# Attention retrieval as one fp32 matmul on unsplit operands, with the memory matrix in two halves

**Profiler page.** How to read it: one execution, slowest core, us unless ns; L and a number is a source line. 1 busy time by engine, 2 the same in 40 slices (tenths; PEclk the granted TensorE clock), 3 DMA queues, 4 the chain that set the end, 5 groups by cost and what they waited for, 6 DMA issues and landing times.

```text
span 1101.4 us, 19943 instructions
## 1 busy us (share of the span) xinstructions
PE 1088.4 (99%) x6752; PEld 991.2 (90%) x6752; DVE 802.6 (73%) x1402; ACT 496.2 (45%) x1127; POOL 515.1 (47%) x546
## 2 busy tenths in 40 slices
PE   7999999999999999999999999999999999999999
PEld 5888999999997899899899898999999998998997
DVE  7999775557778888776767768667676677767664
ACT  5998765667775233433333333233233232333331
POOL 7899682215358425343443525425343353424420
PEclk9999999999999999999999999999999999999999
DMA  5443001011111110210201101110111101102002
GB/s 123 102 109 91 21 1 59 1 65 51 40 39 40 39 58 20 58 58 21 76 19 57 45 32 57 38 57 19 57 57 38 57 19 57 57 19 62 16 2 86
DMA packets 67706, 52.94 MB, mean 48 GB/s; under 512 B 32576, under 2 KB 56384, under 8 KB 67648
## 3 DMA queue, kind: packets, MB, share of 16 engines
q1 hardware_dynamic: 66448, 51.93, 15.7%
q10 hardware_dynamic: 1200, 0.27, 0.1%
HBM read 49.83 MB, written 2.36 MB: 47 GB/s over the span
## 4 chain that ended last, share of the span: by engine, by line
PE 93%; DVE 2%; issue 1%; ACT 1%; POOL 1%; SPq 1%; DMA 0%; POOLq 0%; ACTq 0%; DVEq 0%
PE ps_y L1838 39%; PE ps_h L1838 29%; PE ps_g L1838 14%; PE ps_o L1838 4%; PE ps_p L1883 2%; PE ps_s L1857 2%; PE ps_s L1838 1%; PE ps_y L2124 0%; DVE zl L1275 0%; ACT h_work L1080 0%; PE ps_t L1810 0%; PE ps_t L1822 0%; DVE h L1510 0%; ACT h_work L1078 0%; DMA raw<-in_moe_w_in_dram 0%
## 5 line engine op out<-in xcount | busy, mean ns | idle before, releaser
L771 POOL TENSOR_TENSOR h<-u,p 128x256 f32<-128x256 f32 (+1 forms) x72 | 64.2, 892 | 439.5 <-DVE u L1476 439.5
L1499 DVE SCALAR_TENSOR_TENSOR zl<-h,zh 128x256 fp32r<-128x256 f32 (+1 forms) x256 | 203.7, 813 | 6.6 <-ACT zh L1063 6.6
L1838 PE MATMUL ps_y<-w2c_h,zh 128*128 128x512 f32 x512 | 199.8, 390 | 0.0
L1838 PE MATMUL ps_y<-w2c_l,zh 128*128 128x512 f32 x512 | 199.2, 389 | 0.0
L1838 PE MATMUL ps_y<-w2c_h,zl 128*128 128x512 f32 x512 | 198.9, 388 | 0.0
L1063 ACT ACTIVATE zh<-h 128x256 fp32r<-128x256 f32 (+1 forms) x256 | 106.9, 441 | 134.0 <-POOL h L771 58.9
L865 ACT ACTIVATE s<-ps_h 128x256 f32<-128x256 f32 (+1 forms) x72 | 29.4, 408 | 291.0 <-PE ps_h L1838 291.0
L764 POOL TENSOR_TENSOR w1c_l<-ws,w1c_h 128x1024 fp32r<-128x1024 f32 x36 | 104.8, 2912 | 53.2 <-ACT w1c_h L865 53.2
L1838 PEld LDWEIGHTS ps_y<-w2c_h,zl 128*128 128x128 f32 x512 | 96.1, 188 | 20.1
L1838 PEld LDWEIGHTS ps_y<-w2c_h,zh 128*128 128x128 f32 x512 | 96.2, 188 | 19.0
L1838 PEld LDWEIGHTS ps_y<-w2c_l,zh 128*128 128x128 f32 x512 | 96.2, 188 | 18.4
(11 more groups left out here) (330 smaller groups left out, 3042.3 us busy)
## 6 DMA issues: line engine op xcount, KB each, us to landing
rc<-in_moe_w_dram SPq DMA_DIRECT2D x64, 512.0 KB, 3.6
q_nat<-in_q_dram SPq DMA_DIRECT2D x16, 128.0 KB, 2.5
v_nat<-in_v_dram SPq DMA_DIRECT2D x16, 128.0 KB, 2.4
raw<-in_moe_w_in_dram SPq DMA_DIRECT2D x8, 256.0 KB, 3.3
raw<-in_moe_w_out_dram SPq DMA_DIRECT2D x8, 256.0 KB, 3.5
rc<-in_moe_w_in_dram SPq DMA_DIRECT2D x4, 512.0 KB, 5.6
rc<-in_moe_w_out_dram SPq DMA_DIRECT2D x4, 512.0 KB, 4.2
out_dram<-acc SPq DMA_DIRECT2D x8, 256.0 KB, 2.0
```

The source lines that it names most:

```text
L771: pool.tensor_tensor(h22[:, 0:n], u3[:, 0:n], p5[:, 0:n], ALU.add).then_inc(h22_done, 1)
L1499: dve.scalar_tensor_tensor(out=z_place(u, quarter, 1), in0=rows[:, 0:n], scalar=0.0, in1=z_place(u, quarter, 0).bitcast(F32), op0=ALU.max, ...
L1838: last = pe.matmul(dst, a[x], b[y], start=start and i == 0, stop=stop and i == 2)
```

**Starting point.**

| what | value |
| --- | --- |
| time, median of 3 runs | 1104.39 us (1104.32 to 1105.17) |
| span of the profiled execution | 1101.4 us |
| PE busy | 1088.4 us (99%) |
| DVE busy | 802.6 us (73%) |
| ACT busy | 496.2 us (45%) |
| POOL busy | 515.1 us (47%) |
| chain of waits that ended last | PE 93%, DVE 2%, issue 1%, ACT 1%, POOL 1%, SPq 1% |

**Task.**

```python
def _attn_ref(q, k, v, M_prev, z_prev, beta):
    scale = 1.0 / np.sqrt(D)
    scores = scale * np.matmul(q, k.transpose(0, 1, 3, 2))
    scores = np.where(causal, -1e9, scores)
    a = softmax(scores)
    local = np.matmul(a, v)
    q_p = phi(q)                     # elu(q) + 1
    mem_ret = np.einsum('bhsd,bhde->bhse', q_p, M_prev)
    mem_norm = np.einsum('bhsd,bhd->bhs', q_p, z_prev)[..., None] + 1e-06
    g = 1.0 / (1.0 + np.exp(-beta))[None, :, None, None]
    return g * mem_ret / mem_norm + (1 - g) * local
# then: x = h @ w_in; softplus; @ w_out; then 8 experts weighted by a Sinkhorn matrix
```

**Patch.** The low half of phi(q) transposed (`qpl`) and the halves of the memory matrix are no longer made. `memory` is one fp32 matmul a group, on `mem32` and `qp`. The last 64 values, which shared a tile with the memory matrix, get a tile of their own (`vt_nat`, `vth`, `vtl`). `mem32` has two halves, and pair n loads into half n mod 2; from the third pair on SyncE waits, before this load, for the output of the pair that last used the half. The waits of TensorE on the splits are counted anew.

```diff
--- before.py
+++ after.py
@@ -46,15 +46,15 @@
 DVE_STEPS = [
     ("max", 2), ("parts", -1), ("item", 0), ("sum", 1), ("max", 3), ("phi", 1), ("parts", 0), ("sum", 2),
     ("item", 1), ("max", 4), ("phi", 3), ("parts", 1), ("sum", 3), ("item", 2), ("max", 5), ("x", -1), ("parts", 2),
-    ("parts", 3), ("keep", 0), ("sum", 4), ("item", 3), ("parts", 4), ("parts", 5), ("max", 6), ("item", 4),
+    ("parts", 3), ("keep", 0), ("sum", 4), ("parts", 4), ("parts", 5), ("max", 6), 
     ("x", 0), ("sum", 5), ("parts", 6),
 ]
 DVE_FIRST = [
     ("half", 0), ("gate", 0), ("half", 1), ("phi0", 1), ("max", 0), ("first", 0), ("max", 1), ("first", 1),
-    ("phi0", 3), ("max", 2), ("first", 2), ("keep0", 0), ("sum", 0), ("max", 3), ("sum", 1), ("first", 3),
-    ("max", 4), ("first", 4), ("sum", 2), ("phi", 1), ("parts", 0), ("item", 0), ("parts", 1), ("parts", 2),
+    ("phi0", 3), ("max", 2), ("first", 2), ("keep0", 0), ("sum", 0), ("max", 3), ("sum", 1), 
+    ("max", 4), ("sum", 2), ("phi", 1), ("parts", 0), ("item", 0), ("parts", 1), ("parts", 2),
     ("sum", 3), ("keep", 0), ("item", 1), ("phi", 3), ("parts", 3), ("item", 2), ("sum", 4), ("parts", 4),
-    ("max", 5), ("parts", 5), ("item", 3), ("max", 6), ("x", 0), ("item", 4), ("sum", 5), ("parts", 6),
+    ("max", 5), ("parts", 5), ("max", 6), ("x", 0), ("sum", 5), ("parts", 6),
 ]
 POOL_STEPS = [
     ("eps", 1), ("norm", 1), ("norm", 2), ("norm", 3), ("eps", 2), ("phi", 2), ("eps", 3), ("norm", 4), ("norm", 5),
@@ -153,9 +153,10 @@
         vh, o = at_("vh", o, [P, 2, NT, 3, D], F32R)
         vl, o = at_("vl", o, [P, 2, NT, 3, D], F32R)
 
-        mem_nat, o = at_("mem_nat", o, [P, 2, P])
-        mem_h, o = at_("mem_h", o, [P, 2, 2, P], F32R)
-        mem_l, o = at_("mem_l", o, [P, 2, 2, P], F32R)
+        mem32, o = at_("mem32", o, [P, 2, P])
+        vt_nat, o = at_("vt_nat", o, [P, P])
+        vth, o = at_("vth", o, [P, 2, P], F32R)
+        vtl, o = at_("vtl", o, [P, 2, P], F32R)
         z_nat, o = at_("z_nat", o, [P, 2, P])
         phi_e, o = at_("phi_e", o, [P, NJ, P])
         phi_w, o = at_("phi_w", o, [P, NJ, P])
@@ -165,8 +166,7 @@
         qtl, o = at_("qtl", o, [P, 2, 2, QB], F32R)
         kh, o = at_("kh", o, [P, 2, S], F32R)
         kl, o = at_("kl", o, [P, 2, S], F32R)
-        qph, o = at_("qph", o, [P, 2, S], F32R)
-        qpl, o = at_("qpl", o, [P, 2, S], F32R)
+        qp, o = at_("qp", o, [P, 2, S])
         mask, _ = at_("mask", o, [P, P])
         prob, o = at_("prob", o, [P, POFF[8] + NJ * P])
         pth, ptl = [], []
@@ -520,7 +520,7 @@
                                  src[bass.ds(2 * pair + h, 1), 0:NT * P, :].rearrange("o (j p) d -> p (o j) d", p=P))                        .then_inc(done, 16)
                 if dst is v_nat:
                     for h in range(2):
-                        sp.dma_start(mem_nat[h * QB:(h + 1) * QB, 1, h * D:(h + 1) * D],
+                        sp.dma_start(vt_nat[h * QB:(h + 1) * QB, h * D:(h + 1) * D],
                                      both[h:h + 1, NT * P:S, :].rearrange("o p d -> p (o d)")).then_inc(done, 16)
                 else:
                     sp.dma_start(dst[0:TAIL, NT, :].rearrange("p (h d) -> p h d", h=2),
@@ -554,8 +554,10 @@
                 else:
                     sp.wait_ge(nat_zeroed, 1)
                 load_heads(v_nat, v3, pair, ld_v)
+                if pair > 1:
+                    sp.wait_ge(o_ready, G * pair + 2)
                 for h in range(2):
-                    sp.dma_start(mem_nat[h * D:(h + 1) * D, 0, h * D:(h + 1) * D],
+                    sp.dma_start(mem32[h * D:(h + 1) * D, pair % 2, h * D:(h + 1) * D],
                                  m3[bass.ds(2 * place_of(pair) + h, 1), :, :].rearrange("o p d -> p (o d)")).then_inc(ld_m, 16)
                 if pair:
                     sp.wait_ge(ld_w1, 16 * pair)
@@ -617,7 +619,8 @@
             pool.memset(k_nat[TAIL:P, NT, :], 0.0).then_inc(pool_seq, 1)
 
             pool.wait_ge(pool_seq, 1)
-            pool.memset(mem_nat[:, :, :], 0.0).then_inc(nat_zeroed, 1)
+            pool.memset(mem32[:, :, :], 0.0)
+            pool.memset(vt_nat[:, :], 0.0).then_inc(nat_zeroed, 1)
             pool.memset(ident[:, :], 0.0).then_inc(pool_seq, 1)
             pool.wait_ge(pool_seq, 2)
             pool.affine_select(out=ident[:, :], in_=ident[:, :], compare_op=ALU.not_equal, fill=1.0, base=0,
@@ -665,15 +668,13 @@
 
                     pool.wait_ge(o_ready, G * pair + 2)
                     pool.wait_ge(ld_v, 64 * pair + 64)
-                    pool.wait_ge(ld_m, 32 * pair + 32)
                     settled()
                     pool.tensor_scalar(vh[:, half, :, 0::2, :], v_nat[:, :, :].rearrange("p j (h d) -> p j h d", h=2),
                                        1.0, 0.0, ALU.mult, ALU.add).then_inc(v_split, 1)
-                    pool.tensor_scalar(mem_h[:, half, :, :], mem_nat[:, :, :], 1.0, 0.0, ALU.mult, ALU.add)\
-                        .then_inc(v_split, 1)
+                    pool.tensor_scalar(vth[:, half, :], vt_nat[:, :], 1.0, 0.0, ALU.mult, ALU.add).then_inc(v_split, 1)
                 elif part == 1:
                     pool.wait_ge(v_split, 4 * pair + 4 + 2)
-                    pool.tensor_tensor(mem_l[:, half, :, :], mem_nat[:, :, :], mem_h[:, half, :, :].bitcast(F32),
+                    pool.tensor_tensor(vtl[:, half, :], vt_nat[:, :], vth[:, half, :].bitcast(F32),
                                        ALU.subtract).then_inc(v_split, 1)
                 else:
                     pool.tensor_tensor(vl[:, half, :, 0::2, :], v_nat[:, :, :].rearrange("p j (h d) -> p j h d", h=2),
@@ -882,9 +883,9 @@
                     last = copy(kh[:, half, NT * P:S], bank[:, P:P + TAIL])
                 elif item == 3:
                     act.wait_ge(o_ready, G * pair + 2)
-                    last = copy(qph[:, half, 0:NT * P], bank[:, :])
-                else:
-                    last = copy(qph[:, half, NT * P:S], bank[:, 0:TAIL])
+                    last = copy(qp[:, half, 0:NT * P], bank[:, :])
+                else:
+                    last = copy(qp[:, half, NT * P:S], bank[:, 0:TAIL])
                 last.then_inc(t_hi, 1)
 
             def prep_half_hi(item):
@@ -1256,7 +1257,7 @@
 
         @block.vector
         def _(dve):
-            for s_, n_ in ((t_lo, 5), (phi_done, 1), (phi_nrm, 4), (s_max, NS), (s_inv, NS), (p_lo, NB8),
+            for s_, n_ in ((t_lo, 3), (phi_done, 1), (phi_nrm, 4), (s_max, NS), (s_inv, NS), (p_lo, NB8),
                            (o_lo, G), (h_read, 2), (y_drained, KT)):
                 dve.sem_inc(s_, n_)
 
@@ -1285,10 +1286,6 @@
                                                     op1=ALU.subtract)
                 elif item == 1:
                     last = less(kl[:, half, c0:NT * P], bank[:, c0:NT * P], kh[:, half, c0:NT * P])
-                elif item == 3:
-                    last = less(qpl[:, half, 0:NT * P], bank[:, :], qph[:, half, 0:NT * P])
-                elif item == 4:
-                    last = less(qpl[:, half, NT * P:S], bank[:, 0:TAIL], qph[:, half, NT * P:S])
                 else:
                     for h in range(2):
                         r = rows_of(h)
@@ -1797,8 +1794,11 @@
             def prep(item, pair, half):
 
                 bank = prep_bank(item, pair)
-                if not (isinstance(pair, int) and pair == 0 and item < 3):
-                    pe.wait_ge(t_lo, 5 * pair + item + 5)
+                if item in (0, 4):
+                    if item or not isinstance(pair, int) or pair:
+                        pe.wait_ge(t_hi, 5 * pair + item + 5)
+                elif item == 3 or not isinstance(pair, int) or pair:
+                    pe.wait_ge(t_lo, 3 * pair + item + 3)
                 if isinstance(pair, int) and pair == 0 and item < 3:
                     if item == 2:
                         pe.wait_ge(f_lo, 1)
@@ -1844,7 +1844,7 @@
                 if isinstance(pair, int) and pair == 0 and t < 2:
                     pe.wait_ge(f_lo, 2)
                 else:
-                    pe.wait_ge(t_lo, 5 * pair + (8 if t == NS - 1 else 7))
+                    pe.wait_ge(t_lo, 3 * pair + (6 if t == NS - 1 else 5))
 
                 pe.wait_ge(s_exp, 9 * pair + (8, 9, 11, 13, 15)[t])
                 bank = score_banks(t, half).start
@@ -1873,7 +1873,7 @@
             def probs(b, pair, half):
                 blocks, j0, j1 = PART[b]
                 if isinstance(pair, int) and pair == 0 and b == 0:
-                    pe.wait_ge(t_lo, 8)
+                    pe.wait_ge(t_lo, 6)
                 pe.wait_ge(s_norm, 9 * pair + 9 + blocks[-1] + 1)
                 pe.wait_ge(p_lo, NB8 * pair + NB8 + b - 1)
                 at_ = 0
@@ -1889,16 +1889,16 @@
                 if isinstance(pair, int) and pair == 0 and g == 0:
                     pe.wait_ge(zeroed, 1)
                 pe.wait_ge(o_lo, G * pair + g + G)
-                pe.wait_ge(t_lo, 5 * pair + 10)
```

(11 more changed lines are left out.)

**Forecast.** The prediction took TensorE to bound attention and summed 1104.4 - 1.6 (retrieval) - 0.7 (VectorE) + 6 (stalls in five pairs) = 1108.1 us. It predicted 1108.0 us, range 1102.8 to 1113.0.

**After the run.** Slower: a run takes 1.1% more time than it did.

| | before | after |
| --- | --- | --- |
| median | 1104.78 us (4 runs, 1104.32 to 1106.63) | 1117.33 us (4 runs, 1113.48 to 1120.62) |
| ratio | | 1.011, 95% interval 1.0084 to 1.0137 |
| span of the profiled execution | 1101.4 us | 1117.2 us (that run took 1119.17 us) |

The change made the kernel slower by about 12.5 us, and its runs lie seven microseconds apart. The profiled run was the second slowest of the four, which is why the span grew by more than the median. The stretch of attention that TensorE filled without a gap before now reads as follows, in the view of busy time by stretches; its last three columns are the granted TensorE clock, the share of the DMA engines and GB/s.

The account below looks back on a forecast made before the run.

Parts of the forecast that it names:

- The mechanism and its place: In SyncE's in-order load queue, memory matrix, weights and z stand before keys and queries; last query load 71.65 to 74.3.
- The stall of a pair: At TensorE's query transposes: queries arrive at 76.5, wanted at 75.50; 1.2 us with contention, five pairs, 6 us.
- 2.2 us to land: Last query load of a pair: time taken to land after its move to about 74.3, so arriving at 76.5.
- 0.2 for contention: Query loads against the 512 KB of weights issued just before: raises the stall from 1.0 to 1.2 us.
- The savings: In attention: 1.6 us from the retrieval on TensorE and 0.7 us from VectorE work, taken off 1104.4 us.
- the shorter retrieval: On TensorE, 0.61 and 0.56 us become 0.54 and 0.44: 0.2 us a pair, 1.6 us over eight.
- less work on VectorE: Two subtractions a pair (672 and 221 ns) go, values' first split comes earlier; together 0.7 us.
- The price of fp32 columns: Retrieval on TensorE: 1.70 ns a column, from fp32 matmuls of 384 columns starting every 0.327 us.
- The other side: At the query transposes: queries still land in time through 1.6 us slack, only savings remain, 1102.1 us; faster given 0.17.

Follow-up runs that it names:

- the doubled kernel: Each fp32 retrieval issued twice, against the changed kernel with the memory matrix in three parts and no wait; 1111.15 us, ratio 1.0061 to the kernel before.
- the kernel with eight fillers: Changed kernel plus eight matmuls of 512 columns on zeros ahead of the query transposes in the five waiting pairs; 1117.39 us, ratio 1.011.

**Why the prediction was wrong, though its mechanism was right.**

The kernel got slower by 12.5 us, from 1104.8 to 1117.3 us (ratio 1.011). The main cause is one wait in the queue of loads: before it loads the memory matrix of a pair, SyncE now waits for the value products of the pair two back, and the keys and queries of the next pair stand behind it. With this wait alone added to the kernel before, and the three products kept, it took 1117.9 us. With a third part for the memory matrix and no wait, the changed kernel took 1104.5 us, ratio 0.9997.

- **The mechanism and its place: right.** The prediction said that memory matrix, two weight loads and z would stand before the keys and queries, that the last query load would move by 2.65 us, and that five pairs would pay. Measured from the query transposes of the pair before, that load moved from 11.04 to 13.78 us (41.81 minus 30.77 and 45.20 minus 31.42), by 2.74 us, and there were five waits. With the load of the memory matrix moved behind the queries and its wait kept, the time was 1103.9 us: SyncE may wait, if nothing urgent is behind it.
- **The stall of a pair: too small, and the first term that failed.** The prediction took 2.2 us to land and 0.2 for contention, so a wait of 1.2 us. The changed kernel has the last query loads of the five pairs landing in 2.62, 3.89, 2.78, 2.55 and 3.69 us, 3.1 us in the mean, and five waits of 9.9 us together, not 6. Part of the error was in the number itself: 2.2 us is the median of two loads, and the six such loads of the kernel before took 2.1 to 2.6 us, 2.4 in the median. They also met emptier DMA engines. In the new place weights, z, keys and queries follow each other without a pause and the values come right behind, with the DMA engines' share of busy time at 0.7 to 1.0 in most stretches of 2 us, where it was at most 0.77 around the query loads before.
- **What of the stall is shown.** The 512 KB of weights are only a small part: with small loads in their place (same time of issuing, few bytes) the waits were still 8.7 us and the kernel took 1113.8 us. With the weights issued ahead of SyncE's wait, TensorE's waits were 1.2 us and it took 1105.1 us. So the size of the loss hangs on the 1.1 us for which the two issues hold the queue. That the rest of the longer landing comes from the fuller engines is argued, not shown. The two longest landings, 3.89 and 3.69 us, stand beside issues that were themselves stretched (the last query load 1.38 us instead of 0.63, the value loads behind it 1.77 us instead of 0.92), and the other three took 2.55 to 2.78 us; by that difference these two pairs carry 2.3 of the 9.9 us of waits, and behind them stands all of the slow clock. What stretches an issue, no run shows. In the trace with the wait alone a landing of 3.60 us stands beside an issue of 1.20 us instead of 0.92, so a stretched issue is not the whole of it. The Trainium skill, "DMA: Bandwidth & Descriptors", section "Anatomy of one DMA — SWDGE (gpsimd) path", gives a fixed cost of about 2.0 us that scales with nothing, for another path of issuing. The 2.1 to 2.6 us of the kernel before lie at or above it, and the 2.6 to 3.9 us of the changed kernel do not fit a cost that scales with nothing.
- **The clock: left out of the sum.** The prediction let TensorE wait and then go on at full speed. Behind the two longest waits (2.74 and 2.52 us) the granted clock fell to 0.50, 1.2 GHz, and the way from the query transposes to the next issue of the memory matrix took 9.59 and 10.85 us instead of 8.06, 4.3 us more together. The spread of the runs goes with it: of the changed kernel's four, two with a mean clock of 0.992 took 1119 and 1121 us, that with 0.995 took 1115.5 us and that with 0.998 took 1113.5 us. The Trainium skill, "TensorE: Matmul & The Clock Gate", section "What's actually happening", says that the default state is throttled and activity releases the throttle, and these rows agree. What the clock costs in the end stays open. With eight matmuls on zeros in each wait it stayed up, with four it fell once, but the kernel took 1117.4 and 1116.9 us: the eight outlasted two of the waits, and in both the queries came later still, for a cause that I did not find. The five waits and the clock are one loop, and I can add them up in one trace only.
- **The savings: 2.3 us forecast, none on TensorE.** The prediction let the shorter retrieval save 1.6 us and less work on VectorE 0.7 us. The price of fp32 columns was about right: a retrieval issued twice takes 0.54 us more for 320 columns, and the doubled kernel was 6.7 us slower than with one, where the price made it 7.8. But between transposes and scores the step takes 0.63 us against 0.61 for the three products, and the transposes before it 0.49 against 0.42, so a pair became 0.1 us longer. With the third part and no wait, the runs took 0.7 us longer from their first instruction to their last (1102.5 against 1101.8 us); only the part outside that span, 2.0 instead of 2.6 us, made the times equal. I had taken the products with their edges from the trace and the fp32 matmul without them, from a row in which it follows its own kind. The 0.7 us for two VectorE subtractions and an earlier first split did not show either: in the changed kernel's trace the second pair's query transposes came 0.8 us later, with the clock at half for longer in the first pair, and with the third part they came 0.2 us earlier, at 18.85 us.
- **The other side: not met.** "The queries still land in time" would have given 1102.1 us. Even with the wait gone, that time was not reached (1104.5 us).

**What to carry to other kernels.**

Before adding a wait to an engine that issues loads in order, list what stands behind it in its queue and when each is needed; here the load that waited was not the one that hurt. Put a load with a late deadline behind those with early ones, or give it one more buffer: here either brought all of the loss back. Price a replaced step with both its edges, from the start of the step before to the start of the step behind, and price a load that moves into a burst by landings measured in bursts, not by the median of two quiet ones.

**What the runs showed of the hardware that was not expected.**

- Whole-precision fp32 matmuls with 128 columns of weights stream at the price of those with 8 columns (0.54 us for 320 columns, 1.69 ns each, against 1.70 ns), but take about 0.1 us more where another product stands behind them (0.63 us).
- Issuing a load now and then takes up to 1.4 us longer than its like: the pair of key loads took 2.35 us instead of 0.93 in the kernel with eight fillers, a weight load 1.95 us instead of 0.51 in the kernel before. In the kernel before nothing waited for it; in the kernel with the fillers the next pair waited 1.05 us for its queries.
- A wait of 1.4 to 1.8 us left the granted clock at 1.00, in three cases of the changed kernel's trace; behind the two of 2.5 and 2.7 us it was at 0.50 for some microseconds. With the wait alone in the kernel before, it fell behind waits of 2.0 and 2.1 us and not behind the last, of 2.5 us.
